# A block-diagonal operand written by one VectorE operation with a 0/1 block table, heads innermost

## The edit

`level_w` on VectorE wrote one 64-partition half of w at a time, in two operations, each on its half of the triangle mask `lower`. Now one operation over 128 partitions writes both diagonal blocks' columns (`b=2`): it reads the product once for each `b` and multiplies it by a table `kept` that is 1 only where the partition, the block `b` and the level's block agree. The off-diagonal blocks are so rewritten with zeros. w is laid out as columns by heads, `[P, P, H]`, and so is the product of `level_w` in PSUM; TensorE therefore writes that product, and reads w in `level_t` and `level_z`, with a stride of 8 elements. Where the two halves stood around `level_z` at levels 3 and 4, the one operation stands behind it (level 3) or ahead of it (level 4).

```diff
-    w = copies("w", 1, [P, H, P], F16)
+    w = copies("w", 1, [P, P, H], F16)
...
-    halved = m.sb("ident_band_lower", [P, C + (NL + 1) * (C // 2)], F16)
+    halved = m.sb("ident_band", [P, C + C // 2], F16)
...
-    lower = halved[:, C + C // 2:].rearrange("p (l c) -> p l c", l=NL)
+    kept = m.sb("kept_blocks", [P, 2, C // 2], F16)
+    blocks_at = [sum(C // 2 // s for s in LEVELS[:l]) for l in range(NL)]
...
+                sp.dma_start(kept[C:P, 1, :], kept[0:C, 0, :]).then_inc(halves_in, 16)
...
-        def level_w(u, l, r):
+        def level_w(u, l):
             dve.wait_ge(w_prod[u % 2], levels_of(u, l))
             if u == 0 and l == 0:
                 dve.wait_ge(w_cleared, NL)
-            keep = cast(lower[:, l, :], H).rearrange("p h (m s) -> p h m s", s=LEVELS[l])
-            to = odd_even(w[l][r:r + C, :, r:r + C], l)[:, :, :, 0, :]
-            tt(to, odd_even(whole_(ta[u % 2]), l)[r:r + C, :, :, 0, :], keep[r:r + C], ALU.mult).then_inc(w_ready[u % 2], 1)
+            s, n = LEVELS[l], C // 2 // LEVELS[l]
+            keep = cast(kept[:, :, blocks_at[l]:blocks_at[l] + n], s * H, 3)
+            to = w[l][:].rearrange("p (b m e s) h -> p b m e (s h)", b=2, e=2, s=s)[:, :, :, 0, :]
+            of = ta[u % 2][:].rearrange("p (m e x) -> p m e x", e=2, x=s * H)[:, :, 0, :]
+            tt(to, cast(of, 2), keep, ALU.mult).then_inc(w_ready[u % 2], 1)
...
             if live(y):
-                level_w(y, 3, 0)
                 level_z(y, 2)
-                level_w(y, 3, C)
+                level_w(y, 3)
...
             if live(y):
-                level_w(y, 4, C)
+                level_w(y, 4)
                 level_z(y, 3)
-                level_w(y, 4, 0)
...
             for h in range(H):
-                last = mm(ta[u % 2][:, h * C:h * C + C], nd[u % NS_][:, h, :], t[u % TS][:, h, :], start=True, stop=True)
+                last = mm(ta[u % 2][:].rearrange("p (c h) -> p c h", h=H)[:, :, h], nd[u % NS_][:, h, :], t[u % TS][:, h, :],
+                          start=True, stop=True)
...
-            pe.wait_ge(w_ready[u % 2], 2 * levels_of(u, l))
+            pe.wait_ge(w_ready[u % 2], levels_of(u, l))
...
-                    last = mm(tile(ta[u % 2], r, h), z[u % ZS][r:r + C, h, :], w[l][r:r + C, h, r:r + C],
+                    last = mm(tile(ta[u % 2], r, h), z[u % ZS][r:r + C, h, :], w[l][r:r + C, r:r + C, h],
                               start=False, stop=True, skip_group_check=True)
...
-                last = mm(za[u % 2][:, h * C:h * C + C], w[l][:, h, :], z[u % ZS][:, h, :],
+                last = mm(za[u % 2][:, h * C:h * C + C], w[l][:, :, h], z[u % ZS][:, h, :],
                           start=l < NL - 1, stop=True, skip_group_check=True)
```

More of the change, by code:

```diff
@@ L173, in attention @@
     nd = copies("n_diag", NS_, [P, H, P], F16)
-    w += copies("w_more", NL - 1, [P, H, P], F16)
+    w += copies("w_more", NL - 1, [P, P, H], F16)
     nh = copies("n_high", NS_, [P, H, C], F16)
@@ L349, in constants @@
             select(band[0:C], ALU.is_equal, 0.0, 0, [[-2, C // 2]], 1)
-            fill(lower[0:C], 1.0)
+            fill(kept[:], 0.0)
+            fill(kept[0:C, 0, :], 1.0)
             for l, s in enumerate(LEVELS):
-                v = lower[0:C, l, :].rearrange("p (m s) -> p m s", s=s)
-                select(v, ALU.is_ge, 0.0, -s, [[-2 * s, C // 2 // s], [0, s]], 1)
-                select(v, ALU.is_gt, 0.0, 2 * s, [[2 * s, C // 2 // s], [0, s]], -1)
+                v = kept[0:C, 0, blocks_at[l]:blocks_at[l] + C // 2 // s]
+                select(v, ALU.is_ge, 0.0, -s, [[-2 * s, C // 2 // s]], 1)
+                select(v, ALU.is_gt, 0.0, 2 * s, [[2 * s, C // 2 // s]], -1)
             pool.sem_inc(consts_half, 1)
@@ L380, in z_even @@
             if u == 0:
-                pool.wait_ge(halves_in, 32)
+                pool.wait_ge(halves_in, 48)
             need(pool, u_prod, u - ZS + 1)
@@ L665, in mask @@
             if u == 0:
-                dve.wait_ge(halves_in, 32)
+                dve.wait_ge(halves_in, 48)
             dve.wait_ge(na_prod, 2 * u + 2 - i)
@@ L752, in vector @@
             if live(y):
-                level_w(y, 2, 0)
-                level_w(y, 2, C)
+                level_w(y, 2)
             if live(n):
@@ L763, in vector @@
             if live(x):
-                level_w(x, 0, 0)
-                level_w(x, 0, C)
+                level_w(x, 0)
             if x == 1:
@@ L792, in vector @@
                 level_z(x, 0)
-                level_w(x, 1, 0)
-                level_w(x, 1, C)
+                level_w(x, 1)
             if x == 1:
@@ L845, in first_t @@
             if u == 0:
-                pe.wait_ge(halves_in, 32)
+                pe.wait_ge(halves_in, 48)
             pe.wait_ge(z_first, u + 1)
```

## What the kernel has to compute

```python
k_n = k / (np.linalg.norm(k, axis=-1, keepdims=True) + 1e-06)
state = np.zeros((B, H, D, D), dtype=np.float32)
for t in range(S):
    kt, vt, bt = (k_n[:, :, t], v[:, :, t], beta[:, :, t, None])
    y[:, :, t] = np.einsum('bhd,bhde->bhe', q[:, :, t], state)
    v_old = np.einsum('bhde,bhd->bhe', state, kt)
    state = state + bt[:, :, :, None] * np.einsum('bhd,bhe->bhde', kt, vt - v_old)
# then, on the output: a gated MLP with a spatial product (x @ w_in, w_spatial, w_out),
# then a mixing layer (w_theta, cos and sin, w_tok_r, w_tok_i, w_ch)
```

## Where the time went without the edit

| what | value |
|---|---|
| time, median of 3 runs | 882.64 us (880.52 to 885.01) |
| span of the profiled execution | 889.1 us |
| its instructions | 31663 |
| PE, TensorE matmul | 827.0 us busy, 93% |
| PEld, TensorE weight load | 771.4 us busy, 87% |
| DVE, VectorE | 578.7 us busy, 65% |
| ACT, ScalarE | 438.0 us busy, 49% |
| POOL, GpSimd | 311.2 us busy, 35% |
| attention | about the first 380 us |

### One profiled run, no edit

One profiled execution on the slowest core, in us unless ns is written; L12 is line 12 of the kernel. 1 busy time (PEld: TensorE's weight loads), 2 busy tenths in 40 slices (PEclk: granted clock), 3 DMA queues, 4 the chain that ended last, 5 costly groups with the idle time before them and its releaser, 6 DMA issues.

```text
span 889.1 us, 31663 instructions
## 1 busy us (share of the span) xinstructions
PE 827.0 (93%) x13800; PEld 771.4 (87%) x13800; DVE 578.7 (65%) x1116; ACT 438.0 (49%) x833; POOL 311.2 (35%) x366
## 2 busy tenths in 40 slices
PE   2788988998999898899999999999999999999998
PEld 1677877877878787679999999999999999999997
DVE  6897978898878788657616426346465835646534
ACT  5776767776767666447124124234344433334221
POOL 7785757786748472204100000000012121121220
PEclk9999999999989899899999999999999999999999
DMA  8122111111111200301000000001410100100101
GB/s 298 55 62 105 50 47 45 52 53 44 51 46 34 63 25 22 119 5 52 2 0 1 1 1 0 0 1 63 168 37 0 55 1 1 53 0 0 54 1 54
DMA packets 21681, 38.25 MB, mean 43 GB/s; under 512 B 1841, under 2 KB 15665, under 8 KB 21553
## 3 DMA queue, kind: packets, MB, share of 16 engines
q1 hardware_dynamic: 21552, 36.35, 12.5%
HBM read 31.56 MB, written 4.72 MB: 41 GB/s over the span
## 4 chain that ended last, share of the span: by engine, by line
PE 81%; DVE 6%; issue 6%; ACT 3%; POOL 2%; DMA 1%; SPq 0%; POOLq 0%; DVEq 0%; ACTq 0%
PE dense_ps L1105 16%; PE dense_ps L1107 16%; PE dense_ps L1106 16%; PE t_ps L876 4%; PE front_ps L840 4%; PE z_ps L885 4%; PE t_ps L863 3%; PE side_ps L943 2%; PE front_ps L827 2%; PE side_ps L985 2%; PE t_ps L872 1%; PE extra_ps L997 1%; PE side_ps L968 1%; PE t_ps L852 1%; DVE w_more L678 1%
## 5 line engine op out<-in xcount | busy, mean ns | idle before, releaser
L1307 POOL TENSOR_TENSOR vn_f<-vn_f 128x384 f32<-128x384 f32 x24 | 24.5, 1023 | 393.6 <-ACT vn_f L1352 393.6
L1105 PE MATMUL dense_ps<-w_spatial_pair,vn_pair 128*128 128x384 f32 x336 | 112.2, 334 | 0.0
L1106 PE MATMUL dense_ps<-w_spatial_pair,vn_pair 128*128 128x384 f32 x336 | 112.2, 334 | 0.0
L1107 PE MATMUL dense_ps<-w_spatial_pair,vn_pair 128*128 128x384 f32 x336 | 112.2, 334 | 0.0
L678 DVE TENSOR_TENSOR w_more<-t_ps,ident_band_lower 64x256 f16<-64x256 f32 x192 | 80.2, 418 | 20.9 <-PE t_ps L863 18.0
L465 ACT ACTIVATE t<-t_ps 128x512 f16<-128x512 f16 (+1 forms) x144 | 59.9, 417 | 35.4 <-PE t_ps L876 32.8
L1548 DVE TENSOR_TENSOR vn_pair<-vn_f,vn_pair 128x384 fp32r<-128x384 f32 x48 | 31.6, 661 | 58.7 <-ACT vn_pair L1314 58.7
L1105 PEld LDWEIGHTS dense_ps<-w_spatial_pair,vn_pair 128*128 128x128 f32 x336 | 63.1, 188 | 0.0
L1106 PEld LDWEIGHTS dense_ps<-w_spatial_pair,vn_pair 128*128 128x128 f32 x336 | 63.1, 188 | 0.0
L1107 PEld LDWEIGHTS dense_ps<-w_spatial_pair,vn_pair 128*128 128x128 f32 x336 | 63.1, 188 | 0.0
L1484 DVE BATCH_NORM_STATS2 stats<-v_u_f 128x6 f32<-128x512 f32 x24 | 16.6, 694 | 62.6 <-ACT v_u_f L1372 62.4
(11 more groups left out here) (228 smaller groups left out, 2648.4 us busy)
## 6 DMA issues: line engine op xcount, KB each, us to landing
qT_in<-in_q SPq DMA_DIRECT2D x24, 256.0 KB, 4.0
k_in<-in_k SPq DMA_DIRECT2D x24, 192.0 KB, 3.2
v_in<-in_v SPq DMA_DIRECT2D x24, 192.0 KB, 2.4
outT<-g_f SPq DMA_DIRECT2D x6, 576.0 KB, 3.2
w_spatial_f<-in_w_spT SPq DMA_DIRECT2D x3, 768.0 KB, 7.1
w_in_f<-in_k SPq DMA_DIRECT2D x3, 576.0 KB, 6.8
x_f<-in_k SPq DMA_DIRECT2D x3, 576.0 KB, 8.9
w_in_f<-in_w_in SPq DMA_DIRECT2D x1, 1536.0 KB, 8.0
```

The costliest lines, as they stand in the source:

```text
L1105: mm(out, lhs(LO), rhs(HI), start=first, stop=False)
L1106: mm(out, lhs(HI), rhs(LO), start=False, stop=False)
L1107: return mm(out, lhs(HI), rhs(HI), start=False, stop=last)
L1307: tt(ta[:, r], ta[:, r], xt[:, r], ALU.mult).then_inc(zr_full, 1)
```

## Expected

TensorE was taken as the limit in the first 380 us, where the change acts. From 882.6 us, minus 6 for VectorE's relief, plus 18 for TensorE's strides, came 895 us, with a range from 872 to 940.

## Timing with the edit

Run time went up by 9.8%.

| | before | after |
|---|---|---|
| median of 4 runs each, taken together | 883.83 us (880.52 to 888.42) | 972.26 us (968.68 to 974.97) |
| ratio | | 1.098, 95% interval 1.094 to 1.103 |
| PE busy | 827.0 us, 93% | 942.4 us, 97% |
| PEld busy | 771.4 us, 87% | 889.7 us, 91% |
| DVE busy | 578.7 us, 65% | 560.6 us, 58% |

The changed kernel is slower by 88 us. Where the loss lies is read from the dense part. These are the matmuls of one line of it, which the diff moves from 1105 to 1106, of before and of after; the columns are the duration in ns (lowest, median, highest) and the start in us of the first and of the last.

The account below looks back on a forecast made before the run.

Parts of the forecast that it names:

- the direction: Whole kernel: slower by over 0.5%, chance 0.50; faster by over 0.5% had 0.29, within 0.5% had 0.21.
- TensorE is the limit, and the strides stand against VectorE's relief: First 380 us: TensorE limits, busy 45.88 of 50 us; 6 us gain from VectorE against 18 us for stride 8.
- VectorE saves 0.15 us on each of 120 levels, 18 us of its work, worth 6 us of time: VectorE's writing of w: a level costs 0.69 us instead of 0.84, 18 us less work, 6 us of gain counted.
- w as the stationary operand of level_z at half rate: Eight matmuls of z, 16 bytes between columns of w: 0.46 us for 0.23 if at half rate, 28 us.
- level_w's output in PSUM at half rate: Eight matmuls writing level_w's product at 32 bytes: at half rate, as much again as the stationary read's 28 us.
- w as the moving operand of level_t has slack: Sixteen matmuls of t on two half arrays: 46 ns a pair where 28 would do, so half rate costs 10 us.
- Of the 66 us of all three, a bit under a third counts, 18 us: TensorE's three strided accesses: 66 us if all are slowed; unknown which are, so 18 us counted.
- the prediction's own worst case: All three strided TensorE accesses run at half rate, costing 66 us together.
- The rival explanation: Rival B, follow-up runs: the 691 ns VectorE operation holds the loop; above 900 us with all accesses consecutive; no chance given.

## Afterwards

### Why the prediction had the direction right and the size wrong

The main cause: TensorE's reads and writes with a stride of 8 elements are slower, and above all `level_t`'s read of w as the moving operand. With that one read put back to consecutive elements, and all else as changed, the kernel took 905.4 us, 1.4% above the kernel before; the changed kernel was 9.8% above it. With all three accesses put back it took 890.4 us beside 892.7 of before, ratio 0.998 (interval 0.994 to 1.002).

Point by point:

- *TensorE is the limit, and the strides stand against VectorE's relief.* Right. The forecast was 895 us with a range to 940; the time was 972.3, so the direction held and the range didn't. The direction was given a chance of only 0.50, and the strides' cost was a weighed guess, so that it came out is in part luck.
- *VectorE saves 0.15 us on each of 120 levels, 18 us of its work, worth 6 us of time.* The saving of work is right: VectorE's operations that write w took 80.2 + 20.1 = 100.3 us before, and without the stride 65.6 + 16.5 = 82.1 us, 18.2 us less. Its worth was at most a few us: 2 us measured, and the interval, -6 to +2 us, has zero in it. TensorE hardly waited for VectorE, so there was little to win.
- *w as the stationary operand of level_z at half rate: 0.23 us more on each level, 28 us.* Right in the size of the group's growth. Its eight matmuls went from 0.23 to 0.46 us, on other levels from 0.34 to 0.62; with this read alone put back the ratio fell by 3.1 points, 27 us.
- *level_w's output in PSUM at half rate: as much again.* Right in the same sense. Its eight went from 0.23 to 0.45 us; with it alone put back the ratio fell by 3.7 points, 33 us.
- *w as the moving operand of level_t has slack, 46 ns a pair where 28 would do, so half rate costs 10 us.* This is the step that failed, twice over. The slack was never there: 46 ns is the sixteen's 0.37 us divided by eight. In the trace of before the second pair of matmuls starts 52 ns after the first and every later one 31 ns after the one ahead of it; the rest of the 0.37 us, some 0.12, lies at the start of the group. The chain of waits of before shows it too: ten of the sixteen matmuls take 0.27 us, and the three pairs that are left 0.10.

```profile
320.14 0.27 PE t_ps L876 x10
```

  At half rate this group alone would have grown by 31 x 8 x 120 = 30 us. And the rate was not half: in the changed kernel the pairs start 115 ns apart, a bit over a quarter of the rate before. The group went from 0.37 to 1.02 us, 0.65 x 120 = 78 us where 10 were counted. "Half rate" was a guess: the trace of before had no strided read to size it by.
- *Of the 66 us of all three, a bit under a third counts, 18 us.* Failed too. The weighing made 18 us of 66; all three were slowed, and the groups' growth is 78 + about 31 (0.23 on two of five levels, 0.28 on three, 24 units) + 26 = 135 us. Even the prediction's own worst case, 882.6 - 6 + 66 = 943 us, lay outside its range to 940.

What the sum left out is TensorE's idle time, which longer groups can fall into: it let each group's growth reach the time in full. The profiled executions add up as follows (us):

| kernel | span | TensorE busy | TensorE idle |
|---|---|---|---|
| before | 889.1 | 827.0 | 62.1 |
| all three accesses put back | 887.9 | 826.1 | 61.8 |
| only `level_t`'s read put back | 903.7 | 865.7 | 38.0 |
| pitch of 2, only the output's group long | 886.1 | 839.8 | 46.3 |
| changed | 972.4 | 942.4 | 30.0 |

From before to changed, TensorE's busy time grew by 115.4 us and its idle time fell by 32.1, which makes the 83.3 us between the spans (the medians of the timed runs lie 88 apart). The first microseconds of growth are the cheap ones: with only `level_z`'s weights and `level_w`'s output strided, groups that are 57 us longer cost 15 us of time, 905.4 against 890.4; with only the output's group long, 26 us longer, no loss is seen (887.9 us beside 894.7 of before, one run each). Taken out of the changed kernel, where little idle time is left, the same two are worth 27 and 33 us. So a price per access depends on what else is strided, and the single prices do not add up: put back alone, `level_t`'s read gave 8.4 points of the ratio, `level_z`'s 3.1 and the output 3.7, 15.2 in all, of a loss of 9.8.

The groups' growth of 135 us is 20 more than the growth of the busy time. The windows from 60 to 350 us, first of before and then of after, show one reason (busy us of each engine with its instructions, then the granted clock, the DMA share and GB/s):

```profile
60.00:350.00 290.00, 262.69 (x8943) 230.50 (x8942) 243.48 (x503) 200.84 (x404) 194.25 (x225) 0.95 0.17 51
```

```profile
60.00:350.00 290.00, 287.36 (x7239) 263.60 (x7233) 184.13 (x328) 167.52 (x327) 158.05 (x185) 0.99 0.14 43
```

The granted clock, a mean over time at its two levels of 1.2 and 2.4 GHz, was 0.95 before, with TensorE idle for 27.3 of the 290 us, and 0.99 after, with 2.6 us idle. By an estimate from these two rows that gives back some 0.04 x 290 = 12 us. It is read from the traces and not tested in a run of its own; some 8 us stay unaccounted.

The rival explanation, that one 128x512 operation makes TensorE wait longer for w than two half ones, is ruled out: with the stride gone and this operation kept the loss was gone.

On what decides the cost, the pitch was shortened with VectorE's side unchanged. At 8, 4 and 2 elements (16, 8 and 4 bytes for w) `level_t`'s sixteen took 1.02, 0.57 and 0.37 us, with 115, 60 and 31 ns from pair to pair, and the kernel was 9.8% above, 0.6% above and 0.8% below before (the last two from one run each). The Trainium skill, page SBUF — State Buffer, section Specifications (TRN2), says that accesses which each fall into a new 16-byte line pay a penalty and that two hits in a line are enough for full bandwidth. At 16 bytes the trace agrees. At 8 bytes, two columns to a line, it agrees only in part: `level_z`'s weights are almost at full speed (0.39 us against 0.34), `level_t`'s moving read is at half (60 ns a pair against 31). Whether the cost goes by lines touched or by bytes passed over is left open: 64 and 32 lines in 115 and 60 ns fit both, and no pitch above 16 bytes was run. Nor was it tried whether the moving read is the dearest because two matmuls read at once.

For the output, the Trainium skill, page PSUM — Partial Sum Buffer, section Specifications, has it that any non-contiguous access pattern slows matmuls. For single elements the trace agrees: the eight matmuls took 0.45 us at pitches of 8, 4 and 2 elements alike, and 0.23 at one. For runs of two it does not: the identity matmul of level 0 writes two f32 and skips two, in both kernels, and takes 0.11 us for 256 columns there as on the other levels.

### What to carry to other kernels

A layout that saves one engine an operation is paid by every engine that reads or writes the tile: list the step between neighbouring elements for each of them, and price them together, since one layout switches them all on. Beside a TensorE that was busy over 90% of the time, 18 us of VectorE work were worth about 2 us, inside the noise, and a 16-byte step in TensorE's moving operand cost some 75. When no row shows the pitch, treat its price as open upwards instead of calling it half rate, and widen the range accordingly. Do not read slack out of a group's length divided by its count: compare groups of two lengths, or starts inside one, to part the fixed beginning from the rate. And set an engine's idle time against the sum of the growths: what falls into it is not paid, and the last growth added is paid in full.

### What the runs showed of the hardware that was not expected

- A moving f16 operand with 16 bytes between columns, read by two 64x64 matmuls on the two halves of the array, took 115 ns a pair of 64 columns, 1.8 ns a column; at 8 bytes 60 ns; at 4 bytes, and at consecutive elements, 31 ns, 0.5 ns a column (starts in the traces). Weights of 128 columns had their matmuls 62 ns apart at 16 bytes, 33 at 8, and 29 at 4 bytes and at consecutive elements.
- Matmul output in PSUM costs 56 ns instead of 29 for 64 columns as soon as neighbours are two f32 apart, and no more at eight apart; runs of two f32 with two skipped cost nothing.
- VectorE's operation kept its rate with a 0/1 table and heads innermost, where its runs of elements are consecutive: reading f32 from PSUM and writing 128x512 took 691 ns, and 687 ns for the mask of the same size in the kernel before.
